# Set 0's steps in another order, queries of sets two to five turned by VectorE, masks of sets one to five in slots 8 and 9

**Trace summary.** How to read it: one execution, slowest core, us unless ns; L and a number is a source line. 1 busy time by engine, 2 the same in 40 slices (tenths; PEclk the granted TensorE clock), 3 DMA queues, 4 the chain that set the end, 5 groups by cost and what they waited for, 6 DMA issues and landing times.

```text
span 878.0 us, 25505 instructions
## 1 busy us (share of the span) xinstructions
PE 810.4 (92%) x10756; PEld 737.3 (84%) x10757; DVE 561.7 (64%) x1586; ACT 329.4 (38%) x578; POOL 96.9 (11%) x103
## 2 busy tenths in 40 slices
PE   2576779999999999999999999998999999999995
PEld 2476668888888888888888988797999999999995
DVE  5969898889877986889687952443554332233243
ACT  5366126443544355344544252422421121112131
POOL 1000000000000200002000200031123222222122
PEclk9787899999999999999999999999999999999998
DMA  7952262438323723364324412347325211111000
GB/s 111 285 159 57 63 147 73 87 92 147 61 45 96 127 64 66 92 123 89 64 68 97 97 31 75 74 47 195 76 56 192 63 55 37 45 45 54 18 29 14
DMA packets 165617, 74.93 MB, mean 85 GB/s; under 512 B 131200, under 2 KB 161920, under 8 KB 165120
## 3 DMA queue, kind: packets, MB, share of 16 engines
q1 hardware_dynamic: 160304, 63.45, 33.4%
q0 software_dynamic: 4352, 9.48, 3.6%
q10 hardware_dynamic: 848, 0.39, 0.2%
HBM read 56.75 MB, written 13.41 MB: 80 GB/s over the span
## 4 chain that ended last, share of the span: by engine, by line
PE 79%; DVE 7%; DMA 4%; SPq 3%; ACT 3%; issue 2%; POOL 1%; POOLq 0%; ACTq 0%; DVEq 0%
PE bank L599 21%; PE bank L581 19%; PE bank L669 12%; PE bank L687 11%; PE bank L478 2%; PE bank L498 2%; PE bank L527 2%; PE bank L509 1%; PE bank L559 1%; ACT gram_d L1173 1%; DMA wo_lo<-wo_lo_d 1%; PE bank L447 1%; PE bank L458 1%; DMA kq_in_rows<-in_k 1%; PE bank L654 1%
## 5 line engine op out<-in xcount | busy, mean ns | idle before, releaser
L599 PE MATMUL bank<-wo_hi,g_hi 128*128 128x392 f32 x384 | 136.6, 356 | 11.7 <-DVE g_lo L1642 6.4
L599 PE MATMUL bank<-wo_lo,g_hi 128*128 128x392 f32 x384 | 131.7, 343 | 0.0
L599 PE MATMUL bank<-wo_hi,g_lo 128*128 128x392 f32 x384 | 131.3, 342 | 0.0
L581 PE MATMUL bank<-x_hi,wi_hi 128*128 128x512 f32 x288 | 118.4, 411 | 1.6 <-ACT g_raw L1250 1.4
L1250 ACT ACTIVATE g_raw<-bank 128x512 f32<-128x512 f32 x96 | 57.2, 596 | 162.1 <-PE bank L581 161.9
L581 PE MATMUL bank<-x_lo,wi_hi 128*128 128x512 f32 x288 | 113.6, 395 | 0.0
L581 PE MATMUL bank<-x_hi,wi_lo 128*128 128x512 f32 x288 | 113.6, 394 | 0.0
L1637 DVE SCALAR_TENSOR_TENSOR g_raw<-g_raw 128x512 f32<-128x512 f32 x96 | 65.9, 687 | 71.2 <-ACT g_raw L1250 70.4
L1257 ACT ACTIVATE g_hi<-g_raw 128x512 fp32r<-128x512 f32 x96 | 60.8, 633 | 115.7 <-DVE g_raw L1637 115.7
L1401 ACT ACTIVATE ht_hi<-bank 128x512 fp32r<-128x512 f32 x52 | 31.0, 597 | 162.9 <-PE bank L669 157.6
L599 PEld LDWEIGHTS bank<-wo_hi,g_hi 128*128 128x128 f32 x384 | 72.5, 189 | 19.0 <-issue 11.8
(11 more groups left out here) (233 smaller groups left out, 1529.2 us busy)
## 6 DMA issues: line engine op xcount, KB each, us to landing
wo_lo<-wo_lo_d SPq DMA_DIRECT2D x80, 196.0 KB, 2.7
k_raw<-in_k SPq DMA_DIRECT2D x24, 192.0 KB, 5.2
vals<-in_v SPq DMA_DIRECT2D x48, 96.0 KB, 2.9
kq_in_rows<-in_q SPq DMA_DIRECT2D x6, 768.0 KB, 7.1
x_rows<-stage SPq DMA_DIRECT2D x20, 192.5 KB, 3.7
x_raw<-y_t SPq DMA_DIRECT2D x33, 96.0 KB, 2.5
wo_lo_d<-wo_lo SPq DMA_DIRECT2D x16, 196.0 KB, 2.1
wo_all<-in_moe_w_out SPq DMA_DIRECT2D x4, 768.0 KB, 9.1
```

Of the source, the lines that this page charges most:

```text
L581: mm = pe.matmul(bank[0][:], a[:, m, P * f:P * f + P], x[:, m, :], start=(m == 0 and x is x_hi and a is wi_hi), stop=(m == KT - 1 and a is ...
L599: mm = pe.matmul(acc[i][:, 0:DX], g[f % 2][:, P * i:P * i + P], w, start=(f == 0 and k == 0), stop=(f == FT - 1 and k == 2))
```

**Old kernel.**

| | us |
|---|---|
| median of 3 runs | 882.7 |
| lowest and highest | 880.41, 885.91 |
| profiled execution, its time | 879.75 |
| its span | 878.0 |
| TensorE (PE) busy in the span | 810.4 (92%) |
| VectorE (DVE) busy | 561.7 (64%) |
| ScalarE (ACT) busy | 329.4 (38%) |
| GpSimd (POOL) busy | 96.9 (11%) |

**Computes.**

```python
def _attn_ref(q, k, v, beta):                      # B, H, S, D = 4, 8, 768, 48
    k_n = k / (np.linalg.norm(k, axis=-1, keepdims=True) + 1e-06)
    state = np.zeros((B, H, D, D), dtype=np.float32)
    for t in range(S):
        kt, vt, bt = (k_n[:, :, t], v[:, :, t], beta[:, :, t, None])
        y[:, :, t] = np.einsum('bhd,bhde->bhe', q[:, :, t], state)
        v_old = np.einsum('bhde,bhd->bhe', state, kt)
        state = state + bt[:, :, :, None] * np.einsum('bhd,bhe->bhde', kt, vt - v_old)
    return y
def _moe_ref(x, w_in, w_out):                      # 3072 tokens, 384 -> 2048 -> 384
    h = x @ w_in
    return np.maximum(0.01 * h, h) @ w_out
def _moe2_ref(x, modality_id, w_gate, modality_bias, w1, w2):   # 8 experts, 384 -> 1024 -> 384
    logits = x @ w_gate + modality_bias[modality_id]
    e_idx = np.argmax(logits, axis=1)
    ...
    gate_w = probs[np.arange(N), e_idx]
    for e in range(E):
        mask = e_idx == e
        h = np.maximum(x[mask] @ w1[e], 0.0)
        out[mask] = gate_w[mask, None] * (h @ w2[e])
# reference: attention -> rows of (B*S, H*D) -> _moe_ref -> _moe2_ref
```

**Modification.** Set 0's pass: the products of queries and keys of both chunks come before the merge steps of the inverse, the keys of set 1 are turned on TensorE after the gate weights instead of among them, the outputs of chunk 0 come before the update of chunk 1, and the product of queries and keys of set 1 is no longer made before slot 0. Half of the splits of the input weights move into slots 2 to 6 of tile 0. The queries of sets two to five are loaded in blocks of 32 by 32 (as the keys were) and turned by VectorE in slots 13 and 15; they were loaded in rows, turned on TensorE and copied by ScalarE. The products of queries and keys of sets one to five and their masks are made in slots 8 and 9 of the tile that uses them. All key blocks of a set from three on are loaded in slots 0 to 2 of a tile, and the small copy of gate weights into the low part of the last weights goes from VectorE to ScalarE.

```diff
-PLACED = {("KK", 0, 1, 0): 5, ("KK", 0, 1, 1): 6, ("X", 0, 0): 2, ("X", 0, 1): 0, ("QK", 0, 0, 0): 7, ("QK", 0, 0, 1): 1, ("P", 0, 0): 5,
-          ("QK", 0, 1, 0): 6, ("QK", 0, 1, 1): 3, ("U", 0, 0, 0): 4, ("U", 0, 0, 1): 2, ("P", 0, 1): 0, ("S", 0, 0, 0): 5, ("S", 0, 0, 1): 7,
-          ("KK", 1, 0, 0): 1, ("KK", 1, 0, 1): 2, ("W", 0, 1, 0): 4, ("W", 0, 1, 1): 0, ("KK", 1, 1, 0): 5, ("KK", 1, 1, 1): 7,
-          ("U", 0, 1, 0): 6, ("U", 0, 1, 1): 3, ("Y", 0, 0, 0): 4, ("Y", 0, 0, 1): 0, ("Y", 0, 1, 0): 6, ("Y", 0, 1, 1): 3,
-          ("S", 0, 1, 0): 1, ("S", 0, 1, 1): 2, ("QT", 1, 0): 4, ("QT", 1, 1): 0, ("QT", 1, 2): 6, ("QT", 1, 3): 3,
-          ("QK", 1, 0, 0): 1, ("QK", 1, 0, 1): 2, ("QK", 1, 1, 0): 5, ("QK", 1, 1, 1): 4}
+PLACED = {("KK", 0, 1, 0): 5, ("KK", 0, 1, 1): 6, ("QK", 0, 0, 0): 7, ("QK", 0, 0, 1): 5, ("QK", 0, 1, 0): 6, ("QK", 0, 1, 1): 3,
+          ("X", 0, 0): 2, ("X", 0, 1): 0, ("P", 0, 0): 1, ("P", 0, 1): 2, ("U", 0, 0, 0): 4, ("U", 0, 0, 1): 0,
+          ("S", 0, 0, 0): 7, ("S", 0, 0, 1): 5, ("KK", 1, 0, 0): 1, ("KK", 1, 0, 1): 6, ("W", 0, 1, 0): 4, ("W", 0, 1, 1): 0,
+          ("Y", 0, 0, 0): 3, ("Y", 0, 0, 1): 2, ("U", 0, 1, 0): 7, ("U", 0, 1, 1): 5, ("Y", 0, 1, 0): 4, ("Y", 0, 1, 1): 0,
+          ("S", 0, 1, 0): 3, ("S", 0, 1, 1): 2, ("KK", 1, 1, 0): 1, ("KK", 1, 1, 1): 6,
+          ("QT", 1, 0): 5, ("QT", 1, 1): 0, ("QT", 1, 2): 4, ("QT", 1, 3): 2}
+WI_ORDER = (0, 2, 4, 1, 3, 5)
...
             def gram_q(t, c):
-                for m in range(4):
-                    pe.wait_ge(*is_drained(("QT", t, m)))
+                if t < 2:
+                    for m in range(4):
+                        pe.wait_ge(*is_drained(("QT", t, m)))
+                else:
+                    pe.wait_ge(s.qt_rdy, 4 * (t - 2) + 2 * c + 2)
...
-                    pe.wait_ge(s.wi_split, 2 * KT)
-                    pe.wait_ge(*is_drained(("KK", 1, 1, 1)))
+                    pe.wait_ge(s.wi_split, KT)
+                    pe.wait_ge(*is_drained(("U", 0, 1, 0)))
                 else:
+                    if j == FT // 2:
+                        pe.wait_ge(s.wi_split, 2 * KT)
                     pe.wait_ge(s.hs_ev, j)
...
-                        for odd in range(2):
-                            pe.wait_ge(*is_drained(("QK", 1, 1, odd)))
+                        for step in (("S", 0, 1, 0), ("QT", 1, 2), ("QT", 1, 0), ("KK", 1, 1, 1)):
+                            pe.wait_ge(*is_drained(step))
...
-                    if f == FT - 4:
-                        for m in range(4):
-                            keys_t(1, m)
...
-                if nxt:
-                    if f == 13:
-                        queries_t(n + 2, 0)
-                        queries_t(n + 2, 1)
-                    if f == 15:
-                        gram_q(n + 2, 0)
...
+                    if n >= 1 and f in (8, 9):
+                        gram_q(n + 1, f - 8)
+                    if n == 0 and f in (8, 9):
+                        gram_q(1, f - 8)
...
-                    if f == 13:
-                        queries_t(n + 2, 2)
-                        queries_t(n + 2, 3)
-                    if f == 15:
-                        gram_q(n + 2, 1)
 
             pe.wait_ge(s.ident_rdy, 1)
             pe.wait_ge(s.pads_zero, 1)
...
             for m in range(4):
                 queries_t(0, m)
             gate_weights()
+            turn_gate_weights()
+            gram_q(0, 0)
+            gram_q(0, 1)
+            for m in range(4):
+                keys_t(1, m)
             merge_x(0, 0)
             merge_x(0, 1)
-            turn_gate_weights()
             merge_p(0, 0)
-            gram_q(0, 0)
-            gram_q(0, 1)
+            merge_p(0, 1)
             updates(0, 0)
-            merge_p(0, 1)
             state_sum(0, 0)
             gram_k(1, 0)
             old_values(0, 1)
+            for part in range(2):
+                outputs(0, 0, part)
+            updates(0, 1)
+            for part in range(2):
+                outputs(0, 1, part)
+            state_sum(0, 1)
             gram_k(1, 1)
-            updates(0, 1)
-            for c in range(2):
-                for part in range(2):
-                    outputs(0, c, part)
-            state_sum(0, 1)
             for m in range(4):
                 queries_t(1, m)
-            gram_q(1, 0)
-            gram_q(1, 1)
             up(0, 0)
...
-            def load_key_blocks(t, block):
+            def load_blocks(src, landed, t, block):
                 at = t * P + BLK * block
                 for hh in range(2):
                     for low, dims in ((0, BLK), (1, HD - BLK)):
                         sp.dma_start(k_blocks[quarter(2 * hh + low), :, BLK * block:BLK * block + dims],
-                                     k_heads[hh, at:at + BLK, :, BLK * low:BLK * low + dims]).then_inc(s.kt_in, 16)
+                                     src[hh, at:at + BLK, :, BLK * low:BLK * low + dims]).then_inc(landed, 16)
+
+            def load_key_blocks(t, block):
+                load_blocks(k_heads, s.kt_in, t, block)
+
+            def load_query_blocks(t, block):
+                load_blocks(q_heads, s.qt_in, t, block)
...
-                if f == 14 and is_set(n + 3):
+                if f == 14 and n < 0:
                     sp.wait_ge(*is_filled(("QT", n + 2, 3)))
                     if n == -2:
                         load_rows(k, n + 3)
-                if f in (14, 15) and n >= -1 and is_set(n + 3):
-                    load_key_blocks(n + 3, f - 14)
-                if f in (0, 1) and n >= 0 and is_set(n + 2):
-                    load_key_blocks(n + 2, 2 + f)
-                if f == {-2: 10, -1: 4}.get(n, 7) and is_set(n + 2):
-                    if n < 0:
-                        sp.wait_ge(*is_filled(("KT", n + 2, 3)))
-                    else:
+                if n == -1 and f in (14, 15):
+                    load_key_blocks(2, f - 14)
+                if n == 0 and f in (0, 1):
+                    load_key_blocks(2, 2 + f)
+                if n >= 1 and f < 3 and is_set(n + 2):
+                    if f == 0:
+                        sp.wait_ge(s.qt_rdy, 4 * n)
+                        load_key_blocks(n + 2, 0)
+                    load_key_blocks(n + 2, 1 + f)
+                if n < 0 and f == {-2: 10, -1: 4}[n]:
+                    sp.wait_ge(*is_filled(("KT", n + 2, 3)))
+                    load_rows(q, n + 2)
+                if n >= 0 and 7 <= f < 11 and is_set(n + 2):
+                    if f == 7:
                         sp.wait_ge(s.kt_rdy, 4 * n + 4)
-                    load_rows(q, n + 2)
+                    load_query_blocks(n + 2, f - 7)
...
-            def split_wi(p):
+            def split_wi(i):
+                p = WI_ORDER[i]
                 act.wait_ge(s.wi_in, 16 * KT)
                 c = slice(p % 2 * FF // 2, (p % 2 + 1) * FF // 2)
                 act.activation(wi_hi[:, p // 2, c], wi_raw[:, p // 2, c], ACT.Copy).then_inc(s.wih, 1)
 
             def split_wo(f):
                 act.wait_ge(wo_in[f % 4], f // 4 * 16 + 16)
+                if f == 0:
+                    act.wait_ge(s.wx_rdy, 1)
+                if f >= RING:
+                    act.wait_ge(s.l2_mm, f - RING + 1)
+                    act.wait_ge(wo_kept[f % RING], f // RING * 16)
+                act.activation(wo_lo[f % RING][:, DM:DX], wx_lo[:, f, :].bitcast(F32), ACT.Copy)
                 act.activation(wo_hi[:, f, 0:DM], wo_raw[:, f % 4, :], ACT.Copy).then_inc(s.woh, 1)
 
             def begin_x():
...
-                if nxt and f == 13:
-                    copy_t(q_t, "QT", n + 2, 0)
-                    copy_t(q_t, "QT", n + 2, 1)
...
+                if n == 0 and f in (2, 3, 4):
+                    split_wi(f + 1)
...
-            copy_diag(0, (1, 3))
             keep_gate_weights()
-            copy_diag(0, (0, 2))
+            for m in range(4):
+                copy_t(k_t[1], "KT", 1, m)
+            copy_diag(0)
             copy_p(0, 0)
             split_wi(0)
             copy_u(0, 0, 0)
...
             copy_p(0, 1)
             split_wi(1)
             copy_gram(1, 0, 0)
-            split_wi(2)
-            copy_gram(1, 1, 0)
+            copy_y(0, 0, 0)
+            copy_y(0, 0, 1)
             copy_u(0, 1, 0)
             copy_u(0, 1, 1)
-            copy_y(0, 0, 0)
-            copy_y(0, 0, 1)
-            split_wi(3)
-            split_wi(4)
+            split_wi(2)
             copy_y(0, 1, 0)
             copy_y(0, 1, 1)
+            begin_x()
+            copy_gram(1, 1, 0)
             roots(1)
-            begin_x()
-            split_wi(5)
             for m in range(4):
                 copy_t(q_t, "QT", 1, m)
...
+            def turn_queries(t, c, h):
+                if (c, h) == (0, 0):
+                    dve.wait_ge(s.qt_in, 256 * (t - 1))
+                    dve.wait_ge(*is_filled(("Y", t - 1, 1, 1)))
```

(65 more changed lines are left out.)

**Effect.** New time over old: 1.0359, so slower.

The changed kernel takes 914.8 us (median of 4 runs, 911.96 to 916.33) against 882.4 us before: a ratio of 1.0359, with a 95% interval of 1.0317 to 1.0402. It is slower by some 32 us; 874 had been forecast. The profiled execution has a span of 914.5 us, against 878.0.

A forecast was written before the change was run, and what follows sets the result against it. TensorE was taken to bound the kernel from slot 5 of the first tile to the last attention set, small-step order and VectorE before. 8.2 + 4.5 - 5, near 8 us, 9 with tiny copies on ScalarE, gave 874 us, range 866 to 883.

The forecast's parts named there:

- The price of the masks in slots 8 and 9: Slots 8 and 9: VectorE's backlog makes down products wait about 1 us per set, near 5 us with late weight splits.
- The late splits of the weights: Input weight splits moved into tile 0: counted with the down products' waits over five sets, near 5 us together.
- 8.2 us for the transposes: Sets two to five: query transposes, about 2.1 us per set, leave TensorE, so about 8.2 us go.
- 4 to 5 us ahead of slot 0: Before slot 0: waits for the state sum (3.94 us) and set 1's mask (2.05 us) go, saving 4 to 5 us.
- The rival that was named: Tiles one to three: late low-weight loads plus VectorE's backlog cost 5 to 6 us per set, near 893 us; slower 0.06.

**Why the prediction was wrong: what waits behind a moved step.**

The forecast was 874 us, a gain of 8 to 9 us; the kernel takes 914.8. The main cause of the 32 us lost is the place of the products of queries and keys and of their masks. With those of sets two to five put back into slots 15 and 0, the three turns of slot 15 moved to slots 13 and 14 for that, and all else as changed, the kernel takes 1.0118 times the time before instead of 1.0359: 21 us. With all splits of the input weights put back ahead of tile 0 as well it takes 1.0038: another 7 us. What the last 3 us are is open.

Times within a tile are told by ScalarE's copies of the up products, one per slot, 0 to 15; g is the output of the leaky ReLU, of which VectorE makes the low part.

- **The price of the masks in slots 8 and 9: the step that failed.** The forecast took it as backlog: down products that wait for the low part of g, about 1 us per set, near 5 in all together with the late splits. Such waits did come, 6.7 us over slot 15 of tiles 0 to 3, where the kernel before had none. What the sum left out is what stands behind the mask in VectorE's fixed order: two steps, 0.35 us together, that read the ranks and free their PSUM bank. The mask could begin only after a product that TensorE makes behind the down product of slot 8, and the next gram of keys needed the bank of the ranks: TensorE stood for 2.67 us in each of tiles 1 to 3. Reading the ranks ahead of the mask, with nothing else changed, gave back 1.3 points, 11.4 us.
- **The other ten of the 21 us** came only when products, masks and turns went back together, so no run splits them. The trace with the ranks read first shows where they lie in tile 1: from copy 9 to copy 13 it is still 4.3 us longer than the kernel before, 2.3 of it the two products on TensorE; and from copy 15 to the next tile's copy 1, where these products had stood, nothing was saved: 11.38 us against 10.97. TensorE now waits there, 1.56 us for the low part of g and 0.69 for ScalarE's copy of an up product.
- **The clock behind a wait: not in the sum.** After the 2.67 us the granted clock was 0.72 from 268 to 274 us, where the stretch ahead had 1.00, and six matmuls took 0.60 to 0.79 us where the next ones, at 2.4 GHz, took 0.40. After the wait of 3.99 us in tile 0 the up product's matmuls took 0.63 us, at 1.2 GHz. With the ranks read first the wait of 0.87 us left them at 0.39. "TensorE: Matmul & The Clock Gate" of the Trainium skill, in its section "HAM oscillation — how this bites in real kernels", describes bursts of matmuls that begin at the low clock after a wait for a transfer; these rows agree, here after waits for VectorE.
- **The late splits of the weights: mis-sized.** They were part of the same 5 us. Up product 8 of tile 0 waited 3.99 us for the last of them and then ran at low clock; with them early tile 0 fell from 113.9 to 105.1 us.
- **8.2 us for the transposes: the time went from TensorE and came back as waits.** The stretch that held them, from copy 14 to 15, did fall by 1.76 to 1.81 us in tiles 0 to 3, against 2.1 forecast. But with the masks back in their old places the stretch after it grew by 1.35 us in tiles 1 to 3, and that from copy 1 to 2 of the next tile by 0.75 to 0.8. The forecast read TensorE's 79 of 80 us as the bound of the whole part. From copy 15 of tile 1 on VectorE was busy for 6.23 of 7.60 us in the kernel before, and with the masks back and its turns just ahead for 8.25 of 8.95, while TensorE, busy for all of the 7.60 before, was idle for 1.06. With the turns cut to an eighth 5.8 us came off. "VectorE: DVE Perf Modes" of the Trainium skill, "The three transpose paths", gives VectorE 311 ns, in blocks of 32 by 32 only, and TensorE 390 for a bfloat16 square of 128. By the rows here, in float32 and one behind the other, VectorE takes 0.69 us for four such squares in blocks and TensorE 1.03 us for eight, so here TensorE is the faster one; what decided was which of the two engines the other waits for.
- **4 to 5 us ahead of slot 0: not seen.** The first copy of an up product came at 98.1 us, against 96.0. The waits for the state sum and for the mask did go: the first down product followed without a wait. But the up product now waits 7.0 us for the split of x. ScalarE has the gram copies, the root and the query copies of set 1 ahead of it, and makes the high part of x from 91.8 us on, against 86.2 before. That this order is the cause was read from the trace and not tried.
- **The rival that was named,** loads issued late by SyncE's queue together with backlog, had its direction and a time of 893 us. Of its two parts the loads were the smaller. In tiles 1 to 4 TensorE waited 1.9 us for the low weights, and not at all before; 1.3 us of that stand in slot 6 of tile 2, where the stretch took 10.75 us instead of 7.86, at a granted clock of 0.84.

**What to carry to other kernels.**

Before a step is moved, list what stands behind it in its engine's fixed order, and which banks and operands those steps release to others: a 0.35 us read behind a 2.1 us mask cost 11 us over three tiles. Taking work off the engine that is 92% busy pays only in slots where no other engine is about to set the pace; compare the engines slot by slot, over the slots where the work leaves and where it lands: here two products took 2.3 us of TensorE in each tile where they landed, and the slot that they left gave nothing back. A marker that occurs once per slot, as ScalarE's copy does here, turns two traces into a table that shows the gain and the loss side by side.

**What the runs showed of the hardware.**

A wait of 2.67 us on TensorE cost more than itself: the up product behind it took 3.6 us, with a granted clock of 0.72 over 268 to 274 us; behind the wait of 0.87 us it took 2.35, at a granted clock of 1.00.
